# Two of the first tile's three gated products moved from the MLP block into the attention block

### Which function is being tuned?

```python
# attention, B, H, S, D = 4, 8, 576, 64; all float32
a = softmax(where(causal, -1e9, q @ k.T / sqrt(D)))
local = a @ v
mem_out = (phi(q) @ M_prev) / (phi(q) . z_prev + 1e-6)
x = sigmoid(beta) * mem_out + (1 - sigmoid(beta)) * local     # -> [2304, 512]
# gated MLP, d_ff = 1536
xn = x / sqrt(mean(x * x) + 1e-6) * rms_g
g = xn @ w_gate
x = (g * sigmoid(g) * (xn @ w_val)) @ w_out
# top-1 mixture of 8 experts, F = 1024
e = argmax(x @ router);  out = softmax weight * output gate * (relu(x @ w1[e]) @ w2[e])
```

### What was edited?

The working buffers of the first tile (`sq`, `xn`, `xH`, `xL`), the slots `wo_raw` and the four score banks become shared between the two blocks; the tile buffers lie over attention's input buffers, and the MLP's gate and value banks are the score banks. In the last pair of heads the first tile is squared, normalised, transposed into a score bank and split. After attention's last value product TensorE makes the products of column pieces 0 and 1, and the third is left in the MLP block. The first two pieces of the output weights are loaded in attention. The split of the six pieces, which stood ahead of the first tile's body, is put between its steps, and each output product waits for its own two pieces.

```diff
+def gated_products(pe, sh, b, c):
+    ...
+    for k in range(KD):
+        first, end = k == 0, k == KD - 1
+        for w, start, stop in ((gvH, first, False), (gvL, False, False)):
+            pe.matmul(gate, xH[:, k, :], w[:, 0, k, cols], start=start, stop=stop)
+            pe.matmul(value, xH[:, k, :], w[:, 1, k, cols], start=start, stop=stop)
+        pe.matmul(gate, xL[:, k, :], gvH[:, 0, k, cols], start=False, stop=end)
+        mm = pe.matmul(value, xL[:, k, :], gvH[:, 1, k, cols], start=False, stop=end)
+    return mm
 # attention, SyncE, ahead of the last store of x
+            for c in range(2):
+                sp.dma_start(sh["wo_raw"][:, c, :, :], out_piece(w_out, c)).then_inc(sh["wo_loaded"][c], 16)
 # attention, GpSimd: at n == LAST norm_factor(); ScalarE: at g == 2 * NT * LAST square();
 # VectorE: at g == 2 * NT * LAST + 4 normalise()
 # attention, TensorE
             for g in range(STEPS + 4):
...
+                if g == STEPS + 1:
+                    turn_tile()
                 if 0 <= g - 4 < STEPS:
                     value_product(g - 4)
+            pe.wait_ge(gv_low, NCHUNK)
+            pe.wait_ge(sh["xn_split"], 1)
+            for c in range(2):
+                gated_products(pe, sh, c, c).then_inc(sh["gv_done"], 1)
 # attention, ScalarE: high_tile() at g == STEPS + 1; VectorE: low_tile() at g == STEPS + 2
 # MLP, SyncE
-            for c in range(WO_PIECES):
-                if c >= 2:
-                    sp.wait_ge(wo_low, c - 1)
+            for c in range(2, WO_PIECES):
+                sp.wait_ge(wo_low, c - 1)
 # MLP, TensorE
+                if is_tile(t, 0):
+                    pe.wait_ge(wo_low, 2 * (c + 1))
...
-                products(t, 1, par)
                 if prev:
+                    products(t, 1, par)
...
-                if is_tile(t, 0):
-                    pe.wait_ge(wo_low, WO_PIECES)
...
-            turn_of(0, 0, Y_PREV, xn, xn_ready, 1)
-            products(0, 0, 0)
 # MLP, ScalarE (VectorE alike, with out_low)
                 sigmoid(t, 1, par)
+                if is_tile(t, 0):
+                    out_high(0)
+                    out_high(1)
                 high(t, par, HID0, sH[:, 0:KF, :])
+                if is_tile(t, 0):
+                    out_high(2)
+                    out_high(3)
                 sigmoid(t, 2, par)
...
+                if is_tile(t, 0):
+                    out_high(4)
+                    out_high(5)
                 high(t, par, HID2, sH[:, 2 * KF:3 * KF, :])
...
-            square(0, 0, 0)
-            high(0, 0, Y_PREV, xH[:, :, :])
-            for c in range(WO_PIECES - 2):
-                out_high(c)
             sigmoid(0, 0, 0)
-            for c in range(WO_PIECES - 2, WO_PIECES):
-                out_high(c)
             both(act, body)
```

More of the change, by code:

```diff
@@ L41, in before_first, with out_piece, attention_program @@
     return isinstance(step, int) and step < 0
-def attention_program(nc, sh, gv_chunks, q_pairs, k_pairs, v_pairs, mz_pairs, beta, rms_g, x_dram):
+EARLY = ("q_raw", "k_raw", "qH", "qL", "kH", "kL", "phi_e", "phiH", "phiL")
+def out_piece(w_out, c):
+    return w_out[2 * c * P:2 * (c + 1) * P, :].rearrange("(k p) n -> p k n", p=P)
+def gated_products(pe, sh, b, c):
+    KD, FC = H * D // P, 512
+    xH, xL = sh["xH"], sh["xL"]
+    gvH, gvL = (sh[n][:, :].rearrange("p (m k f) -> p m k f", m=2, k=KD) for n in ("gvH", "gvL"))
+    gate, value = (sh["scores"][:, (2 * m + b) * FC:(2 * m + b + 1) * FC] for m in range(2))
+    cols = slice(c * FC, (c + 1) * FC)
+    for k in range(KD):
[6 more added lines that the diff above has]
+    return mm
+def attention_program(nc, sh, gv_chunks, q_pairs, k_pairs, v_pairs, mz_pairs, beta, rms_g, w_out, x_dram):
     NT = -(-S // P)
@@ L75, in attention_program @@
         gtmp2 = sb("gtmp2", [P, B * H])
[L76 to L80, removed]
+        q_raw, k_raw, qH, qL, kH, kL, phi_e, phiH, phiL = (sh[n] for n in EARLY)
         q_st = [[sb(f"q_st{p}{a}", [P, W], F32R) for a in range(2)] for p in range(2)]
@@ L98, in attention_program @@
         gvH, gvL, gv_raw = sh["gvH"], sh["gvL"], sh["gv_raw"]
-        scores = pb("scores", [P, 4 * 512])
+        scores = sh["scores"]
         turned = [pb(f"turned{i}", [P, 512]) for i in range(2)]
@@ L141, in attention_program @@
         GV_FROM = 2
+        LAST = PAIRS - 1
+        xn, xH, xL = sh["xn"], sh["xH"], sh["xL"]
         PADS = 18
@@ L221, in _ @@
                     store_x(n - 1)
+            sp.wait_ge(qk_stacked, 16 * QK_STACKS * PAIRS)
+            sp.wait_ge(phi_stacked, 16 * PHI_STACKS * PAIRS)
+            for c in range(2):
+                sp.dma_start(sh["wo_raw"][:, c, :, :], out_piece(w_out, c)).then_inc(sh["wo_loaded"][c], 16)
             store_x(PAIRS - 1)
@@ L286, in split_gv, with norm_factor @@
                                    ).then_inc(gv_low, 1)
+            def norm_factor():
+                pool.memset(sh["expo"][:, :], -0.5).then_inc(sh["norm"], 1)
+                pool.wait_ge(sh["sq_done"], 1)
+                pool.tensor_scalar(sh["mean"][:, :], sh["ssum"][:, :], 1.0 / (H * D), 1e-6, ALU.mult, ALU.add
+                                   ).then_inc(sh["norm"], 1)
+                pool.wait_ge(sh["norm"], 2)
+                pool.tensor_tensor(sh["rinv"][:, :], sh["mean"][:, :], sh["expo"][:, :], ALU.pow
+                                   ).then_inc(sh["rinv_ready"], 1)
             for n in range(-1, PAIRS + 1):
+                if n == LAST:
+                    norm_factor()
                 if n + 1 < PAIRS:
@@ L364, in _, with turn_tile @@
             pe.wait_ge(consts_ready, 5)
+            def turn_tile():
+                pe.wait_ge(sh["xn_ready"], 1)
+                for k in range(H * D // P):
+                    mm = pe.transpose(scores[:, 512 + k * P:512 + (k + 1) * P], xn[:, k * P:(k + 1) * P], ident[:, :])
+                mm.then_inc(sh["xn_turned"], 1)
             for g in range(STEPS + 4):
@@ L438, in _, with square, high_tile @@
             high_phi(0)
+            def square():
+                act.wait_ge(sh["x_tile_loaded"][0], 16)
+                act.wait_ge(qk_split, PAIRS)
+                act.wait_ge(phi_ready, PAIRS)
+                act.activation(sh["sq"][:, :], sh["x_tile"][0][:, :], ACT.Square, accum_out=sh["ssum"][:, :]
+                               ).then_inc(sh["sq_done"], 1)
+            def high_tile():
+                act.wait_ge(sh["xn_turned"], 1)
+                act.activation(xH[:, :, :], scores[:, 512:1024], ACT.Copy).then_inc(sh["xn_high"], 1)
             for g in range(STEPS + 2):
@@ L444, in _ @@
                 n = g // (2 * NT)
+                if g == 2 * NT * LAST:
+                    square()
+                if g == STEPS + 1:
+                    high_tile()
                 if n + 1 < PAIRS:
@@ L536, in _, with normalise, low_tile @@
             phi_sum(0)
+            def normalise():
+                dve.wait_ge(sh["rinv_ready"], 1)
+                dve.wait_ge(sh["g_loaded"], 16)
+                dve.wait_ge(phi_split, PAIRS)
+                dve.scalar_tensor_tensor(xn[:, :], sh["x_tile"][0][:, :], sh["rinv"][:, :], sh["g_row"][:, :], ALU.mult,
+                                         ALU.mult).then_inc(sh["xn_ready"], 1)
+            def low_tile():
+                dve.wait_ge(sh["xn_high"], 1)
+                dve.tensor_tensor(xL[:, :, :], scores[:, 512:1024].rearrange("p (k c) -> p k c", c=P),
+                                  xH[:, :, :].bitcast(F32), ALU.subtract).then_inc(sh["xn_split"], 1)
             for g in range(STEPS + 8):
@@ L541, in _ @@
                     low_probs(g - 3)
+                if g == STEPS + 2:
+                    low_tile()
                 if 0 <= g - 5 < STEPS:
@@ L547, in _ @@
                     phi_sum(g // (2 * NT) + 1)
+                if g == 2 * NT * LAST + 4:
+                    normalise()
 def gated_mlp_program(nc, sh, x_dram, w_out, w_router, w1, w2, y_dram, idlist_dram):
@@ L570, in sem @@
             return ctx.enter_context(nc.semaphore(name))
-        gvH, gvL = (sh[n][:, :].rearrange("p (m k f) -> p m k f", m=2, k=KD) for n in ("gvH", "gvL"))
         woH = sb("woH", [P, NC * KF, DM], F32R)
         woL = sb("woL", [P, NC * KF, DM], F32R)
-        wo_raw = sb("wo_raw", [P, 2, 2, DM])
+        wo_raw = sh["wo_raw"]
         wr = sb("wr", [P, KD, 2 * NE])
@@ L578, in gated_mlp_program @@
         x_sb = sh["x_tile"]
[L579 to L586, removed]
+        sq, ssum, mean, expo, rinv, xn, xH, xL = (
+            sh[n] for n in ("sq", "ssum", "mean", "expo", "rinv", "xn", "xH", "xL"))
         sig = [sb(f"sig{i}", [P, FC]) for i in range(2)]
@@ L589, in gated_mlp_program @@
         hid = [sb(f"hid{c}", [P, FC]) for c in range(NC)]
-        sH = sb("sH", [P, NC * KF, P], F32R)
-        sL = sb("sL", [P, NC * KF, P], F32R)
         yr = [sb(f"yr{i}", [P, ROW]) for i in range(2)]
@@ L609, in gated_mlp_program @@
         zrow = sb("zrow", [1, ROW])
```

(83 more changed lines are left out.)

### Where does the old version spend its time?

How to read it: one execution, slowest core, us unless ns; L and a number is a source line. 1 busy time by engine, 2 the same in 40 slices (tenths; PEclk the granted TensorE clock), 3 DMA queues, 4 the chain that set the end, 5 groups by cost and what they waited for, 6 DMA issues and landing times. The chain is left out here.

```text
span 1187.8 us, 19092 instructions
## 1 busy us (share of the span) xinstructions
PE 1092.2 (92%) x6132; PEld 914.4 (77%) x6132; DVE 580.8 (49%) x1240; ACT 443.3 (37%) x919; POOL 476.8 (40%) x516
## 2 busy tenths in 40 slices
PE   1989989999599999999999999999289999999996
PEld 1878878888588888888888888887168888888885
DVE  1889988888543333333333333333471528580510
ACT  2677777776331211121111211111144334444332
POOL 3678888887200000000000000000134868886752
PEclk9999999999899999999999999999689999999998
DMA  6799999987120000000000000002272535662100
GB/s 146 183 235 243 244 228 274 227 229 185 59 90 18 19 19 19 18 18 18 18 18 18 18 18 18 27 9 100 83 256 82 170 116 177 202 210 75 56 24 0
DMA packets 66956, 123.68 MB, mean 104 GB/s; under 512 B 9946, under 2 KB 21506, under 8 KB 66886
## 3 DMA queue, kind: packets, MB, share of 16 engines
q1 hardware_dynamic: 62278, 111.27, 33.2%
q0 software_dynamic: 4608, 11.51, 3.2%
HBM read 70.60 MB, written 16.23 MB: 73 GB/s over the span
## 5 line engine op out<-in xcount | busy, mean ns | idle before, releaser
L757 POOL DMA_INDIRECT idlist<-ids,pos x18 | 18.9, 1050 | 448.9 <-DVE pos L997 448.9
L942 DVE TENSOR_TENSOR gs<-pg,sig 128x512 f32<-128x512 f32 x54 | 37.3, 691 | 243.3 <-ACT sig L880 243.3
L880 ACT ACTIVATE sig<-pg 128x512 f32<-128x512 f32 x54 | 32.3, 598 | 247.2 <-PE pv L794 247.2
L358 PE MATMUL heads_out<-v_hl,pTH 128*128 128x208 f32 x480 | 121.5, 287 | 0.0
L360 PE MATMUL heads_out<-v_hl,pTL 128*128 128x208 f32 x480 | 115.6, 275 | 0.0
L1421 DVE CAST wH<-w_raw 128x1024 fp32r<-128x1024 f32 x56 | 49.2, 879 | 128.7 <-PE ph L1269 84.9
L1428 DVE TENSOR_TENSOR wL<-w_raw,wH 128x1024 fp32r<-128x1024 f32 x64 | 92.6, 1456 | 2.0 <-ACT wH L1349 2.0
L360 PEld LDWEIGHTS heads_out<-v_hl,pTL 128*128 128x128 f32 x480 | 92.4, 193 | 0.0
L358 PEld LDWEIGHTS heads_out<-v_hl,pTH 128*128 128x128 f32 x480 | 92.3, 192 | 0.0
L337 PE MATMUL turned<-ident,probs 128*128 128x128 f32 (+1 forms) x480 | 75.7, 266 | 16.9 <-DVE pTL L506 15.2
L791 PE MATMUL pg<-gvH,xH 128*128 128x512 f32 x216 | 89.1, 413 | 1.4 <-DVE xL L950 1.4
(11 more groups left out here) (189 smaller groups left out, 2842.5 us busy)
## 6 DMA issues: line engine op xcount, KB each, us to landing
w_raw<-w SPq DMA_DIRECT2D x64, 512.0 KB, 4.3
kH_st<-kH SPq DMA_DIRECT2D x64, 144.0 KB, 2.8
kL_st<-kL SPq DMA_DIRECT2D x64, 144.0 KB, 3.0
gv_raw<-gv_chunks SPq DMA_DIRECT2D x12, 512.0 KB, 5.4
v_raw<-v_pairs SPq DMA_DIRECT2D x16, 320.0 KB, 3.8
y_mid<-yr SPq DMA_DIRECT2D x18, 264.0 KB, 2.1
q_raw<-q_pairs SPq DMA_DIRECT2D x16, 288.0 KB, 3.7
k_raw<-k_pairs SPq DMA_DIRECT2D x16, 288.0 KB, 5.0
```

The costliest lines, as they stand in the source:

```text
L358: pe.matmul(out[:, 0:WIDE], pTH[g % 2][:, part], values, start=False, stop=False, skip_group_check=True)
```

### How long did it take before?

| what | value |
| --- | --- |
| median of three runs | 1192.25 us |
| the profiled execution's own time | 1189.54 us |
| its span in the profile | 1187.8 us |
| TensorE busy (PE) | 1092.2 us, 92% |
| VectorE busy (DVE) | 580.8 us, 49% |
| GpSimd busy (POOL) | 476.8 us, 40% |
| ScalarE busy (ACT) | 443.3 us, 37% |
| mean granted TensorE clock | 0.98 of full speed |

### What did the forecast say?

TensorE was taken as bound on both sides of the attention-MLP seam and in all later tiles; the first tile ending near 353.3 us against 358.0 gives 4.7 us less, 1187.5 us, range 1184 to 1191.2.

### Did it help?

The edit saved 1.1% of the run time.

The kernel after took 1178.93 us (median of five runs, 1175.28 to 1183.9), against 1192.05 us before (five runs). The ratio is 0.9893, with a 95% interval of 0.9872 to 0.9914: by that ratio about 12.8 us less, where 4.7 us were forecast. The profiled execution took 1177.61 us with a span of 1175.5 us, 12.3 us under the span before.

The account below looks back on a forecast made before the run.

Parts of the forecast that it names:

- all later tiles are bound by TensorE and shift along: Tiles behind the first: bound by TensorE, they only start earlier, so the whole kernel takes 4.7 us less.
- the work at the seam: Between attention and the gated MLP: transposes and two products moved ahead end the first tile at 353.3 us, against 358.0.
- Products ahead of the seam: End of attention: two of the first tile's three products, 48 matmuls 0.23 us apart, take 11.3 us from 313.0 us.
- the tile's new work in attention: End of attention, about 312.2 us: new square, normalisation and splits on ScalarE and VectorE add 0.8 us before the products.
- The gap that is left: After the two products: block close about 0.8 us, sigmoid table load 1.28 us, sigmoid, two VectorE products; TensorE resumes near 328.7 us.
- The clock: Behind the remaining gap, from near 328.7 us: TensorE perhaps slow for a while, with no size given.
- Late output weights: First tile's second output product: weights split later, pieces landing about 4 us after slots free; start near 341.5 us, about 2 us late.
- The first tile ended: End of the MLP's first tile: 2.8 + 0.5 + 5.6 + 2.8 us of TensorE work remain, ending near 353.3 us.

### Why was the prediction right on the seam and wrong on the total?

**The main cause of the miss.** Of the 12.3 us between the two profiled spans, 5.85 us were gained up to the end of the first tile (the copy of its result began at 352.19 us, before at 358.04 us) and 6.3 us, 0.37 us a tile, in the 17 tiles behind it. The prediction said that "all later tiles are bound by TensorE and shift along". They are bound by TensorE, but they did not only shift: their matmuls came faster. Giving `xH` and `xL`, the split tile that TensorE holds as the stationary operand, a new home in SBUF, the on-chip memory, changed their start against that of the weights they are multiplied with from 128 to 0 bytes modulo 256, and the starts of the product's matmuls went from 232 to 227 ns apart, at the full granted clock. With these two buffers alone moved in the kernel before, the kernel took 0.995 (0.993 to 0.9969) of its time, some 6.0 us less; with them alone put back by 128 bytes in the kernel after, 0.9955 (0.9937 to 0.9973) was left, some 5.4 us, and the 17 tiles took 476.6 us as they did before (476.9). These 5.4 us are what the forecast of 4.7 us was about, the work at the seam, so that part was near. So the change is two: new work order at one seam, and a new layout for the whole MLP. The diff showed both; the prediction costed one, and took a matmul's pace for a constant.

**Products ahead of the seam: right.** They were forecast from 313.0 to 324.3 us and ran from 313.47 to 324.57 us, at the full clock. That they met within 0.5 us is partly luck: in the four kernels with the new schedule they started between 312.31 and 314.16 us, with the end of attention. 0.8 us had been set for the tile's new work in attention; TensorE got a 1.14 us wait for VectorE's copy of a head's output, ahead of which VectorE's split of the tile (0.69 us) now stands:

```profile
312.15 0.33 PE L389 MATMUL heads_out<-mz_hl,phi_st 128*128 128x130 f32 x1 [1.14 <-DVE o_sb L580]
```

**The gap that is left: right but for one part.** A smaller gap was forecast, made of the end of the block, the load of ScalarE's sigmoid table, and the work up to the first transpose. ScalarE began the sigmoid table load at 324.85 us, 0.3 us after TensorE's last product where 0.8 us was assumed, the load took 1.28 us, and TensorE resumed at 328.40 us after 3.83 us (forecast 328.7 us).

**The clock: no number had been set.** The prediction had TensorE "perhaps slow for a while" behind the gap. It was a half clock over most of the third product. These are stretches of the kernel after, each with busy times by engine, then the granted clock, DMA share and GB/s:

```profile
313.40:324.60 11.20, 11.16 (x51) 8.90 (x49) 1.32 (x4) 0.00 (x0) 3.42 (x5) 1.00 0.09 28
324.60:328.40 3.80, 0.00 (x1) 0.03 (x1) 1.95 (x6) 3.54 (x6) 1.97 (x9) 0.83 0.08 9
328.40:334.00 5.60, 5.60 (x16) 4.56 (x17) 4.87 (x6) 1.81 (x3) 0.00 (x0) 0.51 0.33 98
334.00:338.00 4.00, 4.00 (x23) 3.42 (x22) 2.25 (x2) 2.98 (x4) 0.00 (x0) 1.00 0.32 124
```

The clock fell while TensorE stood, and when it resumed the granted clock was 0.51, so 1.2 GHz, until 334 us. The third product took 329.14 to 336.95 us, 7.8 us; four groups of six at 1.36 us would be 5.4 us. So that product took 2.4 us longer.

**Late output weights: right in kind, some 1 us too late.** The second output product was forecast to wait about 2 us for its weights and to start near 341.5 us. The pieces did land late (ScalarE waited 4.38 us for the third), and VectorE, which splits them, got to the hidden values only behind them:

```profile
339.45 0.68 DVE L1011 TENSOR_TENSOR sL<-turn,sH 128x512 fp32r<-128x512 f32 x1
```

So the low part that this product needs was there at 340.13 us, and TensorE came to it at 340.58 us. VectorE worked without a break from 335.69 us up to that split, so the half clock did not set its end. Without the 2.4 us of half clock TensorE would have come at about 338.2 us, by an estimate from these rows, and would have waited 1.9 us: the two terms cover each other. No run took the half clock away, but the wait is there in two other runs of the new schedule, where the third product took 7.6 and 7.2 us in place of 7.8 and the split came 0.9 and 0.4 us later behind TensorE's restart. With all operands moved by 128 bytes (first line), and with the hidden values alone moved by 64 (second line), the second output product began so:

```profile
339.91 0.51 PE L870 MATMUL py<-woH,sH 128*128 128x512 f32 x1 [0.51 <-DVE sL L1011]
341.31 0.50 PE L871 MATMUL py<-woH,sH 128*128 128x512 f32 x1 [0.88 <-DVE sL L1012]
```

The first tile ended at 352.19 us, forecast 353.3 us.

**Two read ports.** The Trainium skill, page "TensorE: Matmul & The Clock Gate", section "Step-by-step: what each phase is for", states that TensorE has two independent read ports into SBUF, and that loading the next weights takes no read bandwidth from the running matmul. That alone gives no reason for the place of the stationary operand to matter. Here 128 bytes of it cost 5 to 6 ns a matmul, so for this pair of operands the measurement decides.

**What stays open.** Which part of the chip the two reads meet in was not shown, nor whether 256 is the period: only distances of 0, 128 and 192 were seen. Nor does the distance explain all: with the hidden values put at distance 0, the third output product of a tile went from 230 to 227.5 ns a matmul, but the first two stayed at 229 to 230. And 11.4 us of two separate effects against 12.8 us together is within the intervals.

### What carries over to other kernels?

A diff that moves buffers is a layout change for every later instruction that reads them: price the loop behind the seam from its own matmul starts, and look there first when the total and the seam don't agree. Where TensorE is bound on back-to-back matmuls with a new stationary operand each, compare the start of both operands in SBUF; a shift of 128 bytes was worth half a per cent here. And where a slow clock and a late transfer fall into the same stretch, ask how much of one the other hides before adding them; here 2.4 us of half clock hid, by the estimate above, a wait of 1.9 us.

### What did the runs show of the hardware that was not expected?

With 128 x 128 stationary and 128 x 512 moving operands of this type, at the full clock, matmuls started 227 ns apart at distance 0 modulo 256 bytes (gate and value products after, experts in all runs), about 230 ns at 192 (output products after) and 232 to 233 ns at 128 (both kinds before). The exception: the first two output products of a tile kept 229 to 230 ns when they were put at distance 0. Moving both operands by 128 bytes left the 227 ns as they were. The recorded duration of the weight load does not show it: the line of one such load has a median of 188 ns before

```profile
L793 PEld LDWEIGHTS pg<-gvH,xL x216: 187/188/330, 325.3 to 821.7; 128*128 128x128 f32 x108
```

and the same 188 ns after

```profile
L64 PEld LDWEIGHTS scores<-gvH,xL x216: 187/188/331, 314.2 to 809.7; 128*128 128x128 f32 x108
```

Only the time from one matmul's start to the next tells, and no row of the profile's page gives that outright.
